# Variance sums by two fp32r products, output weights split two steps sooner, last output tile in halves

**Profiler page.** How to read it: one execution, slowest core, us unless ns; L and a number is a source line. 1 busy time by engine, 2 the same in 40 slices (tenths; PEclk the granted TensorE clock), 3 DMA queues, 4 the chain that set the end, 5 groups by cost and what they waited for, 6 DMA issues and landing times.

```text
span 442.1 us, 7167 instructions
## 1 busy us (share of the span) xinstructions
PE 432.9 (98%) x2934; PEld 413.5 (94%) x2934; DVE 260.0 (59%) x433; ACT 149.9 (34%) x284; POOL 144.5 (33%) x97
## 2 busy tenths in 40 slices
PE   9799999999999999999999999999999999999997
PEld 8688789899999999999999999999999999889985
DVE  2565999864359735344523337948567559999120
ACT  1145443473221411113532334461242243516221
POOL 1534432458233223322745332242233252400000
PEclk9899999999999999999999999999999999999999
DMA  6977720222202111111202202202202200001112
GB/s 200 320 259 282 226 88 1 96 97 96 93 3 95 42 54 46 50 49 49 97 6 90 95 1 95 96 0 96 95 1 95 91 5 2 1 1 71 73 47 95
DMA packets 13888, 36.52 MB, mean 83 GB/s; under 512 B 1560, under 2 KB 3104, under 8 KB 13856
## 3 DMA queue, kind: packets, MB, share of 16 engines
q1 hardware_dynamic: 13856, 36.07, 24.5%
HBM read 32.91 MB, written 3.15 MB: 82 GB/s over the span
## 4 chain that ended last, share of the span: by engine, by line
PE 91%; DVE 5%; DMA 2%; issue 1%; ACT 0%; SPq 0%; DVEq 0%
PE ps L532 10%; PE ps L534 10%; PE ps L533 10%; PE ps L554 10%; PE ps L555 10%; PE ps L553 10%; PE ps L644 3%; PE ps L643 3%; PE ps L642 3%; PE ps L406 2%; PE ps L444 2%; PE ps L621 2%; PE ps L622 2%; PE ps L623 2%; PE ps L433 2%; PE ps L489 2%
## 5 line engine op out<-in xcount | busy, mean ns | idle before, releaser
L728 ACT ACTIVATE hh<-ps 128x384 fp32r<-128x384 f32 x64 | 31.4, 494 | 177.0 <-PE ps L534 177.0
L992 DVE SCALAR_TENSOR_TENSOR hl<-ps,hh 128x384 fp32r<-128x384 f32 x64 | 35.3, 556 | 88.9 <-ACT hh L728 88.9
L532 PE MATMUL ps<-cen_h,w1h_b 128*128 128x384 f32 x128 | 44.2, 345 | 0.0
L532 PE MATMUL ps<-cen_h,w1h_a 128*128 128x384 f32 x128 | 43.9, 343 | 0.0
L534 PE MATMUL ps<-cen_h,w1l_b 128*128 128x384 f32 x128 | 43.2, 338 | 0.0
L534 PE MATMUL ps<-cen_h,w1l_a 128*128 128x384 f32 x128 | 43.2, 337 | 0.0
L555 PE MATMUL ps<-hh,w2l_b 128*128 128x384 f32 x128 | 43.2, 337 | 0.0
L554 PE MATMUL ps<-hl,w2h_b 128*128 128x384 f32 x128 | 43.2, 337 | 0.0
L553 PE MATMUL ps<-hh,w2h_b 128*128 128x384 f32 x128 | 43.2, 337 | 0.0
L533 PE MATMUL ps<-cen_l,w1h_a 128*128 128x384 f32 x128 | 43.1, 337 | 0.0
L533 PE MATMUL ps<-cen_l,w1h_b 128*128 128x384 f32 x128 | 43.1, 336 | 0.0
(11 more groups left out here) (161 smaller groups left out, 1007.8 us busy)
## 6 DMA issues: line engine op xcount, KB each, us to landing
raw_a<-in_mlp SPq DMA_DIRECT2D x16, 512.0 KB, 4.7
raw_b<-in_mlp SPq DMA_DIRECT2D x16, 512.0 KB, 4.3
chunks<-in_qkv SPq DMA_DIRECT2D x12, 512.0 KB, 6.2
chunks<-in_qkv SPq DMA_DIRECT2D x22, 256.0 KB, 5.4
out<-out_sb SPq DMA_DIRECT2D x12, 256.0 KB, 2.0
raw_a<-in_val SPq DMA_DIRECT2D x2, 512.0 KB, 4.3
raw_b<-in_out SPq DMA_DIRECT2D x2, 512.0 KB, 4.2
seq_c<-const_seq SPq DMA_DIRECT2D x1, 768.0 KB, 6.1
```

The lines of the kernel that those rows point to most:

```text
L532: mm(bank, wh_, xh, start=r == 0, stop=False)
L728: nc.scalar.activation(hh[:, slot, j], ps[j][:, 0:TB], ACT.Relu).then_inc(s_hh, 1)
L992: stt(hl[:, slot, j], ps[j][:, 0:TB], 0.0, hh[:, slot, j].bitcast(F32), ALU.max, ALU.subtract).then_inc(s_hl, 1)
```

**Timings so far.**

| | before |
|---|---|
| median of the runs | 442.76 us |
| the profiled execution: its time, its span | 443.93 us, 442.1 us |
| TensorE products, busy | 432.9 us (98%) |
| VectorE, busy | 260.0 us (59%) |
| ScalarE, busy | 149.9 us (34%) |
| GpSimd, busy | 144.5 us (33%) |
| the chain that ended last | TensorE 91%, VectorE 5%, DMA 2% |

**Reference program.**

```python
# 1: decaying linear attention in blocks of 64 (8 heads of 64) -> x (B, S, D)
intra = einsum('bhic,bhjc->bhij', qb, kb) * Dmask;  intra = einsum('bhij,bhjd->bhid', intra, vb)
out   = intra + einsum('bhid,bhde->bhie', qb * lam_pow, kv_state)
kv_state = lam_block * kv_state + einsum('bhsd,bhse->bhde', kb * rev_pow, vb)
# 2: Fourier mixing, layer norm, MLP
u  = x + real(fft(fft(x, axis=1), axis=2))
mu = mean(u, -1);  var = mean((u - mu) ** 2, -1)
ch = maximum(((u - mu) / sqrt(var + 1e-06)) @ w_ch1, 0) @ w_ch2
x  = u + ch
# 3: gate from a causal convolution of 5 taps, value, output projection
gate = sigmoid(sum_k conv_w[k] * xp[:, k:k + S]);  out = (gate * (x @ w_val)) @ w_out
```

**Patch.** It has three parts. (1) The sums of squares are split, by a copy on ScalarE and a subtraction on GpSimd, into two fp32r parts, and the variance is two fp32r products instead of one fp32 product; the tile of 1/D gets an fp32r copy. (2) The split of the output weights into high and low parts moves from behind the MLP's steps to step 29. (3) The last of the 12 output tiles is computed, copied and stored in two halves of 256 columns, in two PSUM banks.

```diff
+        ones_r = sb("ones_r", [P, P], F32R)
...
+                square_part.append(sb_in(parts_of_squares, f"square_part{b}", [P, 2, S], F32R))
...
+        def out_pieces(o):
+            if o < NB * 3 - 1:
+                return [(4 + o % 4, slice(0, D))]
+            return [(4 + (o + e) % 4, slice(e * D // 2, (e + 1) * D // 2)) for e in range(2)]
... store, SyncE
-                sp.wait_ge(s_osb, o + 1)
-                sp.dma_start(out_d[b, c], out_sb[:, o % 2]).then_inc(s_out[o % 2], 16)
+                for e, (_, cols) in enumerate(out_pieces(o)):
+                    sp.wait_ge(s_osb, o + e + 1)
+                    sp.dma_start(out_d[b, c][:, cols], out_sb[:, o % 2, cols]).then_inc(s_out[o % 2], 16)
... variance, TensorE
-                pe.wait_ge(s_vs, 2 * (i + 1))
+                pe.wait_ge(s_vh, b + 1)
+                pe.wait_ge(s_vl, b + 1)
...
-                mm(ps[(COS, SIN)[hf]][:, 0:TB], ones[:, :], ln_tmp[b][:, 0, hf * TB:(hf + 1) * TB],
-                   start=True, stop=True).then_inc(s_var, 1)
+                hi, lo = (square_part[b][:, e, hf * TB:(hf + 1) * TB] for e in range(2))
+                mm(bank, ones_r[:, :], hi, start=True, stop=False)
+                mm(bank, ones_r[:, :], lo, start=False, stop=True).then_inc(s_var, 1)
... project, TensorE
+                    for e, (i, cols) in enumerate(out_pieces(o)):
...
+                            mm(bank, gh[:, kk, tok], wo_part(kk, 0)[:, cols], start=kk == 0, stop=False)
+                            mm(bank, gh[:, kk, tok], wo_part(kk, 1)[:, cols], start=False, stop=False)
+                            m = mm(bank, gl[:, kk, tok], wo_part(kk, 0)[:, cols], start=False, stop=kk == R - 1)
... ScalarE
+            def squares_hi(b):
+                act.wait_ge(s_vs, 4 * (b + 1))
+                copy(square_part[b][:, 0], ln_tmp[b][:, 0]).then_inc(s_vh, 1)
...
+                if st.m in (3, 16):
+                    squares_hi(st.m // 16)
...
                     split_hi(value_splits())
+                    act.wait_ge(s_raw[1], 32 * (NG + 1))
+                    act.wait_ge(s_ch, R * (M - 2))
+                    split_hi(out_splits())
 
             each_step(mlp_step)
             x3_hi(2)
-            act.wait_ge(s_raw[1], 32 * (NG + 1))
-            act.wait_ge(s_ch, R * (M - 2))
-            split_hi(out_splits())
... GpSimd
+            def squares_lo(b):
+                pool.wait_ge(s_vh, b + 1)
+                tt(square_part[b][:, 1], ln_tmp[b][:, 0], square_part[b][:, 0].bitcast(F32), ALU.subtract).then_inc(s_vl, 1)
...
+                if g in (2, 9):
+                    squares_lo(g // 9)
```

More of the change, by code:

```diff
@@ L146, in program @@
             gv = sb_in(values, "gv", [P, R, TB])
+        with ExitStack() as parts_of_squares:
+            square_part = []
+            for b in range(B):
+                sb_in(parts_of_squares, f"spectra_ahead{b}", [P, 2 * S + b * (NC * YW - R * S)])
+                square_part.append(sb_in(parts_of_squares, f"square_part{b}", [P, 2, S], F32R))
         sb("region2_rest", [P, B * NC * YW])
@@ L175, in program @@
         s_sum, s_mean, s_cen, s_sq, s_var = (sem(n) for n in ("s_sum", "s_mean", "s_cen", "s_sq", "s_var"))
-        s_vs, s_pad = sem("s_vs"), sem("s_pad")
+        s_vs, s_vh, s_vl, s_pad = (sem(n) for n in ("s_vs", "s_vh", "s_vl", "s_pad"))
         s_ve, s_ln, s_sd, s_rstd, s_cenh = (sem(n) for n in ("s_ve", "s_ln", "s_sd", "s_rstd", "s_cenh"))
@@ L384, in _ @@
                 b, c = divmod(o, NC)
-                sp.wait_ge(s_osb, o + 1)
-                sp.dma_start(out_d[b, c], out_sb[:, o % 2]).then_inc(s_out[o % 2], 16)
+                for e, (_, cols) in enumerate(out_pieces(o)):
+                    sp.wait_ge(s_osb, o + e + 1)
+                    sp.dma_start(out_d[b, c][:, cols], out_sb[:, o % 2, cols]).then_inc(s_out[o % 2], 16)
             for i in range(2):
-                sp.wait_ge(s_out[i], 16 * (NB * 3 // 2))
+                sp.wait_ge(s_out[i], 16 * (NB * 3 // 2 + i))
         @block.tensor
@@ L510, in variance @@
                     pe.wait_ge(s_ye, YE * N)
-                mm(ps[(COS, SIN)[hf]][:, 0:TB], ones[:, :], ln_tmp[b][:, 0, hf * TB:(hf + 1) * TB],
-                   start=True, stop=True).then_inc(s_var, 1)
+                bank = ps[(COS, SIN)[hf]][:, 0:TB]
+                hi, lo = (square_part[b][:, e, hf * TB:(hf + 1) * TB] for e in range(2))
+                mm(bank, ones_r[:, :], hi, start=True, stop=False)
+                mm(bank, ones_r[:, :], lo, start=False, stop=True).then_inc(s_var, 1)
             def mlp_hidden(st):
@@ L633, in project @@
                     o = tb * 3 + t
[L634 to L645, removed]
+                    tok = slice(t * P, (t + 1) * P)
+                    for e, (i, cols) in enumerate(out_pieces(o)):
+                        if o >= 4:
+                            pe.wait_ge(s_osb, o + e - 3)
+                        bank = ps[i][:, cols]
+                        for kk in range(R):
+                            if t == 0:
+                                pe.wait_ge(s_gh, R * tb + kk + 1)
+                                pe.wait_ge(s_gl, R * tb + kk + 1)
+                            mm(bank, gh[:, kk, tok], wo_part(kk, 0)[:, cols], start=kk == 0, stop=False)
+                            mm(bank, gh[:, kk, tok], wo_part(kk, 1)[:, cols], start=False, stop=False)
+                            m = mm(bank, gl[:, kk, tok], wo_part(kk, 0)[:, cols], start=False, stop=kk == R - 1)
+                        m.then_inc(s_op, 1)
             value(0)
@@ L732, in split_group @@
                 split_hi(group_splits(g % 2)[part:part + 1])
+            act.wait_ge(s_set, 1)
+            copy(ones_r[:, :], ones[:, :]).then_inc(s_set, 1)
             for n in range(N):
@@ L825, in store @@
                     o = tb * 3 + t
-                    act.wait_ge(s_op, o + 1)
                     if o >= 2:
                         act.wait_ge(s_out[o % 2], 16 * (o // 2))
-                    copy(out_sb[:, o % 2], ps[4 + o % 4][:, :]).then_inc(s_osb, 1)
+                    for e, (bank, cols) in enumerate(out_pieces(o)):
+                        act.wait_ge(s_op, o + e + 1)
+                        copy(out_sb[:, o % 2, cols], ps[bank][:, cols]).then_inc(s_osb, 1)
             x3_hi(3)
@@ L906, in chunk_pair @@
                 if b == 0 and c == 0:
-                    dve.wait_ge(s_set, 2)
+                    dve.wait_ge(s_set, 3)
                 tt(sd[:, c], y[:, c], y[:, c + 3], ALU.add).then_inc(s_r6, 1)
```

**Effect.** Run time went down by 0.55%.

The changed kernel took 441.34 us against 443.77 us before (medians of 22 runs each). The ratio is 0.9945, with a 95% interval of 0.9927 to 0.9963, so 1.6 to 3.2 us of 443.77 are gone. The profiled execution took 441.89 us, its span is 440.1 us.

What follows compares the result with a forecast made beforehand. The prediction took TensorE to bound the kernel. From 442.8 us it took off 1.1 (variance), 0.9 (wait for the gated values) and 0.2 (tail), giving 440.6 us, between 439.7 and 442.2.

Steps and rivals of the forecast that it cites:

- TensorE bounds: From 225 us to the end TensorE waits once, 0.9 us; only its work, that wait and the tail can move the time.
- The variance saves 1.1 us: At the variance products, four fp32r products replace two fp32 ones: 0.72 for 1.28 us, saving 0.56 a batch, 1.1 in all.
- The wait for the gated values goes, 0.9 us: Near the MLP's end, earlier output-weight subtractions bring the gated values over 2 us sooner; TensorE's 0.86 us wait goes whole.
- The finish before it would be slowed by 1 us instead: Subtractions moved to about 361 to 368 us slow VectorE's first finish by perhaps 1 us and free the second by 3.3.
- The tail gains 0.2 us: After the last product, half-size copy and store save 0.3 to 0.5 us, narrow products add 0.25; net 0.2 saved.
- one term: In the last output tile, 24 products of 256 columns for 12 of 512 add 0.25 us, at about 0.02 fixed each.
- The other term: After the last product, a half copies in about 0.35 us and stores a little quicker: 0.3 to 0.5 us saved.
- The strongest way to a slower end: Weight loads pace the last tile's narrow products (+1.7 us) and slowed VectorE keeps the 0.9 us wait: 443.1 us.

**Why the prediction was right.**

The prediction was 440.6 us (a fall of 2.2 us), in a range of 439.7 to 442.2 and most likely within 1%. Measured were 441.34 us, in that range, beside 443.77 us for the kernel before: a ratio of 0.9945 (0.9927 to 0.9963), or 2.4 us less. The forecast fall of 2.2 us is the part that can be judged. The 440.6 us also carry their starting point, 442.76 us, the median of three runs, which was 1 us low. From the first product of the MLP to the end, where all parts of the change act, the profiled executions differ by 2.6 us.

The main cause is that TensorE sets the end, and lost 1.2 us of products and a wait of 0.9 us. Two parts did most of it, and each alone shortened that stretch by 1.1 us: the variance in fp32r products, and the earlier split of the output weights. The last tile in halves brought about 0.5 us.

- **TensorE bounds.** This held. TensorE is busy for 98% of the span before and after, and the pieces taken off it add up (1.1 + 1.1 + 0.5 us alone, 2.6 together).
- **The variance saves 1.1 us.** Right, in size and in reason: two fp32r products stand for each fp32 one. From the first variance product to the second MLP product behind it there were 1.46 us, and there are 0.87: 0.59 us in each of two batches. With every fp32 variance product issued twice the same distance was 2.76 us, so one costs 0.65 us, and two fp32r ones 0.35. That the copy on ScalarE and the subtraction on GpSimd cost nothing held too: with the variance changed alone no new wait came.
- **The wait for the gated values goes, 0.9 us.** Right, and the reason held. TensorE had waited 0.9 us until VectorE had multiplied the first value products by the gate. VectorE came to that late, since GpSimd's subtractions for the output weights ran beside its last finish, the two multiplications and two additions that end the MLP for a token block. With GpSimd's subtractions left out of the kernel before and nothing moved, VectorE's last finish took 3.6 us instead of 7.0 and the wait was gone; with the subtractions held back in the changed kernel, the 7.0 us and the wait of 0.9 us returned, though ScalarE's copies stayed early. The size was 0.2 us low, for the product behind the wait starts slowly too: the distance over the wait was 1.08 us longer than without.
- **The finish before it would be slowed by 1 us instead**, since the subtractions move beside it. Wrong, with no effect on the sum. It was not slowed at all (1.83 and 1.82 us). The forecast put the subtractions at 361 to 368 us by the pace of the value weights' (6.6 us for four); they took 5.1 us and were over at 366.1, before that finish began at 366.6. The 1 us was also no measure of what a full meeting costs: with the subtractions held until that finish began, it took 7.0 us and TensorE waited 0.9 us again. A delay of 1 us, as forecast, would have stayed within the 2.4 us of slack that the same run shows (3.3 us of delay, 0.9 of wait), but no run tried it.
- **The tail gains 0.2 us.** The last output tile in two halves gained 0.4 us from its first product to the end, and 0.5 over the whole stretch, in one execution; the times settle nothing for this part alone (ratio 0.9998, 0.9976 to 1.002). The direction held, the sum was low, since one term was: 24 products of 256 columns were to cost 0.25 us more than 12 of 512, on the thought of a fixed 0.02 us for each product. They cost 0.06: they start 0.119 us apart, the wide ones 0.233. With all twelve tiles in halves, 132 more products made the stretch 0.4 us longer and not 2.7. The other term, 0.3 to 0.5 us for copy and store, was right: the copy is 0.37 us for 0.58, and the end comes 2.2 us behind it for 2.5.
- **The strongest way to a slower end** needed narrow products paced by weight loads of 0.19 us. They are not at 256 columns: the loads last 0.19 us there too, but start 0.12 us apart like the products and overlap each other. At 128 something does set a floor: with the last tile in quarters products start 0.111 us apart, and the stretch was 2.2 us longer.

**What to carry to other kernels.**

Where TensorE sets the end, look for the few products that still run in fp32: one of 384 columns costs 0.65 us and two fp32r ones 0.35, if the split into high and low parts fits on engines with time to spare and ahead of the product. Here that was 0.6 us for each batch. An engine off the chain can set the end by what it does beside the one on it: place GpSimd's work on tensors in SBUF where VectorE reads one input from PSUM, and away from where it reads two from SBUF (the finish took 3.6 us in the first place and 7.0 in the second). Work out the slack behind it too: of a delay of 3.3 us 2.4 were free. A delay beyond the slack is dear: a step later for the centred values gave a wait of 2.4 us that cost about 4.

**What the runs showed of the hardware that was not expected.**

- fp32r products cost by their columns down to 256 (0.233 us for 512, 0.175 for 384, 0.119 for 256), and then no less: 0.111 us for 128.
- A wait of TensorE of 0.9 us left the granted clock at 1.00, as the kernel before shows from 376 to 384 us. One of 2.4 us was followed by about 3 us at 0.50, in both kernels that had it, and cost some 1.6 us more than its own length.
- Stretches at 0.50 also come early in the kernel, where it waits for its inputs, and not alike in each execution. Of the 22 runs of the changed kernel, 8 had a mean granted clock of 1.000 and a median span of 438.3 us, and 13 had 0.996 and 440.1 us. The part under study moved the time by as much, so a distance inside the trace told more than a time.
- GpSimd's subtractions of 128x512 tiles took 1.29 us each beside VectorE operations with a PSUM input and 1.96 us beside ones with two inputs in SBUF. Both engines pay: VectorE's four took 7.0 us for 3.6.
